# First chunk's last round reordered, and fourteen weight subtractions moved from VectorE to GpSimd

**Profile.** The page is one execution under the profiler, slowest core; times in us unless marked ns, Lnnn a source line. Parts: engine busy times, 40 slices in busy tenths (PEclk is TensorE's granted clock), DMA queues, the critical chain, the costliest instruction groups (busy, mean ns, idle before and its releaser), DMA issues.

```text
span 1057.4 us, 25185 instructions
## 1 busy us (share of the span) xinstructions
PE 1027.6 (97%) x10320; PEld 892.2 (84%) x10320; DVE 649.7 (61%) x1711; ACT 504.2 (48%) x1134; POOL 6.8 (1%) x34
## 2 busy tenths in 40 slices
PE   7889999999999999999999999999999999999998
PEld 6777778788878878888888888898999989899898
DVE  7999987888788878887876344342423424233332
ACT  6776656556565555556555434332423324233232
POOL 2000000000000000000000000000000000000000
PEclk9999999999999999999999999999999999999999
DMA  6641102111211212122200610001001010010000
GB/s 180 197 137 39 39 16 69 39 39 39 70 39 43 51 55 55 50 50 61 47 17 2 236 62 29 32 1 60 1 1 60 1 60 1 1 60 0 30 0 30
DMA packets 65695, 52.89 MB, mean 50 GB/s; under 512 B 29232, under 2 KB 58032, under 8 KB 65584
## 3 DMA queue, kind: packets, MB, share of 16 engines
q1 hardware_dynamic: 65152, 51.04, 16.4%
q10 hardware_dynamic: 432, 0.30, 0.1%
HBM read 41.88 MB, written 9.44 MB: 49 GB/s over the span
## 4 chain that ended last, share of the span: by engine, by line
PE 83%; DVE 9%; ACT 6%; issue 3%; POOL 0%; DVEq 0%; ACTq 0%; POOLq 0%
PE psum L793 24%; PE psum L795 24%; PE psum L794 24%; PE psum L630 3%; ACT rz L981 2%; PE psum L622 2%; PE psum L703 1%; PE psum L737 1%; PE psum L708 1%; DVE w_lo L1483 1%; DVE rd L1327 1%; PE psum L692 1%; PE psum L774 1%; DVE g_full L1495 1%; PE psum L778 1%
## 5 line engine op out<-in xcount | busy, mean ns | idle before, releaser
L956 ACT CAST g_hi<-g_full 128x512 fp32r<-128x512 f32 x120 | 74.5, 621 | 331.0 <-PE psum L795 193.9
L1483 DVE TENSOR_TENSOR g_lo<-g_full,g_hi 128x512 fp32r<-128x512 f32 x120 | 82.6, 688 | 209.3 <-ACT g_hi L956 209.3
L793 PE MATMUL psum<-x_hi,w_hi 128*128 128x512 f32 x432 | 172.9, 400 | 0.6 <-DVE state L1398 0.6
L794 PE MATMUL psum<-x_lo,w_hi 128*128 128x512 f32 x432 | 168.6, 390 | 0.2 <-issue 0.2
L795 PE MATMUL psum<-x_hi,w_lo 128*128 128x512 f32 x432 | 168.9, 391 | 0.0
L981 ACT ACTIVATE rz<-rd,head_mask 96x256 f32<-96x256 f32 x220 | 99.6, 501 | 20.2 <-DVE rd L1327 20.1
L793 PEld LDWEIGHTS psum<-x_hi,w_hi 128*128 128x128 f32 x432 | 81.6, 189 | 17.2 <-DVE state L1398 1.5
L795 PEld LDWEIGHTS psum<-x_hi,w_lo 128*128 128x128 f32 x432 | 81.4, 188 | 17.5
L794 PEld LDWEIGHTS psum<-x_lo,w_hi 128*128 128x128 f32 x432 | 81.7, 189 | 16.2 <-issue 0.6
L793 PE MATMUL psum<-g_hi,w_hi 128*128 128x512 f32 x216 | 84.5, 391 | 0.0
L795 PE MATMUL psum<-g_hi,w_lo 128*128 128x512 f32 x216 | 84.1, 389 | 0.0
(11 more groups left out here) (149 smaller groups left out, 2110.6 us busy)
## 6 DMA issues: line engine op xcount, KB each, us to landing
w_raw<-in_moe_w_out SPq DMA_DIRECT2D x7, 768.0 KB, 7.6
vt<-in_v SPq DMA_DIRECT2D x48, 96.0 KB
vn<-in_v SPq DMA_DIRECT2D x48, 96.0 KB, 2.6
x_scratch<-x_out SPq DMA_DIRECT2D x18, 256.0 KB, 2.3
x_in<-x_scratch SPq DMA_DIRECT2D x6, 768.0 KB, 4.8
out_y<-o_sb SPq DMA_DIRECT2D x5, 768.0 KB, 4.0
rt<-in_r SPq DMA_DIRECT2D x39, 96.0 KB
kt<-in_k SPq DMA_DIRECT2D x39, 96.0 KB
```

What stands on the lines that cost most here:

```text
L793: mm(o, a_hi, b_hi, start=first, stop=False, skip_group_check=True)
L794: mm(o, a_hi, b_lo, start=False, stop=False, skip_group_check=True)
L956: return nc.scalar.copy(hi, src).then_inc(ready, 1)
L1483: return tt(lo, src, hi.bitcast(F32), SUB).then_inc(ready, 1)
```

**Timings so far.**

- time, median of 3: 1059.41 us (1058.52 to 1061.77)
- profiled execution: 1059.08 us, span 1057.4 us
- TensorE busy: 1027.6 us (97%)
- VectorE busy: 649.7 us (61%)
- ScalarE busy: 504.2 us (48%)
- GpSimd busy: 6.8 us (1%)

**Task.**

```python
def _attn_ref(r, k, v, w, u):                 # 4 x 8 heads, 768 steps, 48 wide
    for t in range(S):
        cur = np.einsum('bhd,bhe->bhde', u[None] * kt, vt)
        y[:, :, t] = np.einsum('bhd,bhde->bhe', rt, state + cur)
        state = wt[:, :, :, None] * state + np.einsum('bhd,bhe->bhde', kt, vt)

x = attn.transpose(0, 2, 1, 3).reshape(3072, 384)
gate = 1.0 / (1.0 + np.exp(-(x @ w_gate)))    # 384 x 1536
x = (gate * (x @ w_val)) @ w_out              # 384 x 1536, 1536 x 384
h = np.maximum(x @ w_in, 0.0)                 # 384 x 2048
out = (h * h) @ w_out2                        # 2048 x 384
```

**Patch.** In the first chunk's last round VectorE splits the first two blocks of x before the remaining pair steps, and the third at the end; TensorE starts gate and val on the blocks it has, with the transposes for the next chunk between them. The third block of x and the early y use other PSUM banks. Of the 36 thirds of the first layer's weights, 14 get their low part from GpSimd, which starts each group when the near copies of a given round are under way. In the second chunk ScalarE does the high parts of three thirds in slot 5 and of one in each slot after it. ScalarE's first instruction is a sigmoid in place of a copy.

```diff
@@ -208,7 +208,7 @@
 
         psum = ctx.enter_context(nc.psum_tensor("psum", [P, 8, PSUM_COLS], F32))
         GATE, VAL, TR, FAR, MISC = 3, 4, 5, 6, 7
-        RF_EARLY, KG_EARLY, Y_EARLY = 1, 2, GATE
+        RF_EARLY, KG_EARLY, Y_EARLY = 1, 2, 0
         KV_EARLY = TB_EARLY = VAL
 
         def h_bank(f):
@@ -217,7 +217,7 @@
 
         def x_banks(c):
 
-            return (RF_EARLY, KG_EARLY, VAL) if isinstance(c, int) and c == 0 else (TR, VAL, MISC)
+            return (RF_EARLY, KG_EARLY, TR) if isinstance(c, int) and c == 0 else (TR, VAL, MISC)
         def far_64(b0, b1):
 
             return slice(128 * (b0 % 2), 128 * (b0 % 2) + 128 * (b1 - b0))
@@ -276,6 +276,7 @@
         w_in = [sem(f"w_in{i}") for i in range(PARTS * NQ)]
         whi_ready = sem("whi_ready")
         wlo_ready = sem("wlo_ready")
+        wlo_pool = sem("wlo_pool")
 
         gate_done = sem("gate_done")
         val_done = sem("val_done")
@@ -379,7 +380,7 @@
         def split_in_chunk(slot):
 
             i = PARTS * THIRDS + slot - FIRST_SPLIT_SLOT
-            return i if PARTS * THIRDS <= i < FIRST_SPLITS else None
+            return i if PARTS * THIRDS <= i < FIRST_SPLITS and i not in ON_POOL else None
 
         def splits_at_end(f, part):
 
@@ -390,6 +391,25 @@
             return []
 
         FIRST_SPLIT_SLOT = 5
+
+
+        POOL_LO = {1: (2,), 2: (5,), 3: (6, 7, 8), 4: (9, 10, 11), 5: (18, 19, 20), 6: (24, 25, 26)}
+        ON_POOL = [i for thirds in POOL_LO.values() for i in thirds]
+
+        def lo_counts(piece):
+
+            thirds = range(THIRDS * (piece + 1))
+            on_pool = sum(i in ON_POOL for i in thirds)
+            return len(thirds) - on_pool, on_pool
+
+        def hi_in_chunk(slot):
+
+            first = PARTS * THIRDS
+            if slot == FIRST_SPLIT_SLOT:
+                return range(first, first + THIRDS)
+            i = first + THIRDS + slot - FIRST_SPLIT_SLOT - 1
+            return range(i, i + 1) if slot > FIRST_SPLIT_SLOT and i < FIRST_SPLITS else range(0)
+
         X3_SPLIT_AT = 6
 
         def landed(i):
@@ -605,6 +625,15 @@
                                                      pattern=[[-2 * h * sign, 16 // h], [0, h]],
                                                      channel_multiplier=sign))
             assert done[0] == CONST_DONE
+
+            for n, thirds in POOL_LO.items():
+
+
+                pool.wait_ge(near.sem, near.after(n, 4 if n < G else 1))
+                for i in thirds:
+                    pool.wait_ge(whi_ready, i + 1)
+                    raw, hi, lo = third_of(i)
+                    nc.gpsimd.tensor_tensor(lo, raw, hi.bitcast(F32), ALU.subtract).then_inc(wlo_pool, 1)
 
 
 
@@ -789,30 +818,37 @@
                 pe.wait_ge(y_ready, (c + 1) * G)
                 transpose_x(c, 2)
 
+            def weights_split(piece):
+
+                by_dve, by_pool = lo_counts(piece)
+                pe.wait_ge(wlo_ready, by_dve)
+                at_least(pe, wlo_pool, by_pool)
+
             def three(o, a_hi, a_lo, b_hi, b_lo, first, last):
                 mm(o, a_hi, b_hi, start=first, stop=False, skip_group_check=True)
                 mm(o, a_hi, b_lo, start=False, stop=False, skip_group_check=True)
                 return mm(o, a_lo, b_hi, start=False, stop=last, skip_group_check=True)
 
-            def up(m, f, part):
+            def up(m, f, part, blocks=range(KC)):
 
 
                 if f > 0:
                     pe.wait_ge((sig_ready, g_ready)[part], m * F1 + f)
                 q, cols = f // QF, slice(f % QF * P, (f % QF + 1) * P)
                 if isinstance(m, int) and m == 0 and f % QF == 0:
-                    pe.wait_ge(wlo_ready, THIRDS * (PARTS * q + part + 1))
-                for c in range(KC):
+                    weights_split(PARTS * q + part)
+                for c in blocks:
                     if f == 0 and part == 0:
                         pe.wait_ge(xlo_ready, m * KC + c + 1)
                     last = three(psum[:, GATE + part, :], w1_hi[q][:, part, c, cols], w1_lo[q][:, part, c, cols],
                                  x_hi[:, c, :], x_lo[:, c, :], c == 0, c == KC - 1)
-                last.then_inc((gate_done, val_done)[part], 1)
+                if blocks[-1] == KC - 1:
+                    last.then_inc((gate_done, val_done)[part], 1)
 
             def down(m, f):
 
                 if isinstance(m, int) and m == 0 and f % QF == 0:
-                    pe.wait_ge(wlo_ready, THIRDS * PARTS * (f // QF + 1))
+                    weights_split(PARTS * (f // QF) + 2)
                 pe.wait_ge(glo_ready, m * F1 + f + 1)
                 for i in range(KC):
                     cols = slice(i * P, (i + 1) * P)
@@ -857,16 +893,24 @@
                         pe.wait_ge(td_ready, n + 2)
                         pe.wait_ge(kh_ready, n + 1)
                         key_value(n, n % 2, KV_EARLY)
+                up(0, 0, 0, (0,))
                 pe.wait_ge(ysm.sem, ysm.after(G - 1, 7))
                 pe.wait_ge(y_ready, G)
-                pe.wait_ge(sup.sem, sup.after(G - 2, 3))
+                pe.wait_ge(kh_ready, G)
                 transpose_x(0, 2)
                 transpose_next(G, MISC)
-
-            def chunk(c, m, last=False):
+                up(0, 0, 0, (1,))
+                pe.wait_ge(sup.sem, sup.after(G - 2, 3))
+                up(0, 0, 1, (0,))
+                open_chunk(1)
+                up(0, 0, 1, (1,))
+                up(0, 0, 0, (2,))
+                up(0, 0, 1, (2,))
+
+            def chunk(c, m, begun=False, last=False):
                 pe.wait_ge(td_ready, c * G + 1)
                 for g in range(G):
-                    for slot in range(SLOTS):
+                    for slot in range(2 if begun and g == 0 else 0, SLOTS):
 
                         if slot == 0 and g == 0:
                             open_chunk(c)
@@ -882,7 +926,7 @@
             stay_awake(TR, 12)
             first_chunk()
 
-            chunk(1, 0)
+            chunk(1, 0, begun=True)
             with pe.Fori(2, NC - 1) as c:
                 chunk(c, c - 1)
             chunk(NC - 1, NC - 2, last=True)
@@ -895,7 +939,7 @@
                 if f == 0:
                     pe.wait_ge(x3lo_ready, (t + 1) * KC)
                 if isinstance(t, int) and t == 0 and f % QF == 0:
-                    pe.wait_ge(wlo_ready, FIRST_SPLITS + THIRDS * (f // QF + 1))
+                    weights_split(NP1 + f // QF)
                 if isinstance(t, int) and t == 0 and h_bank(f) == VAL:
                     pe.wait_ge(g_ready, NC * F1)
                 at_least(pe, q_ready, t * F2 + f - 3 if f >= 3 else t * F2)
@@ -907,7 +951,7 @@
 
             def project(t, f, first_tile, at_end=False):
                 if first_tile and f % QF == 0:
-                    pe.wait_ge(wlo_ready, FIRST_SPLITS + THIRDS * (NR + f // QF + 1))
+                    weights_split(NP1 + NR + f // QF)
                 if first_tile and f == 0:
                     pe.wait_ge(x2_ready, NC * KC)
                 pe.wait_ge(qlo_ready, t * F2 + f + 1)
@@ -1159,8 +1203,8 @@
                 for g in range(G):
                     for slot in range(5 if g == 0 else 0, SLOTS):
                         feed(m, FPU * g + slot // 3, slot % 3)
-                        if first and split_in_chunk(g * SLOTS + slot) is not None:
-                            split_weights(split_in_chunk(g * SLOTS + slot))
+                        for i in hi_in_chunk(g * SLOTS + slot) if first else ():
+                            split_weights(i)
                         attention(c, g, slot, last)
                 for i in range(KC):
                     split_block(c, i)
@@ -1173,7 +1217,7 @@
             load_first(act, 1)
             act.wait_ge(const_ready, IDENT_DONE)
             act.wait_ge(clear_ready, 1)
-            copy(rz[2][:, 0, 0, 0:HALF], att[0:HD, 0, 0, 0:HALF])
+            nc.scalar.activation(rz[2][:, 0, 0, 0:HALF], att[0:HD, 0, 0, 0:HALF], ACT.Sigmoid)
             first_chunk()
             chunk(1, 0, first=True)
             for c in range(2, NC - 1):
@@ -1473,19 +1517,26 @@
                     result_in_blocks(dve, tt, n, 0, n, 0)
                     result_in_blocks(dve, tt, n, 0, n, 1)
                     near_weights_early(n)
+                    if n == G - 1:
+                        split_x(0, 0)
+                        split_x(0, 1)
                     ahead(*PAIR_STEPS[len(first):])
-                    if n > 0:
+                    if 0 < n < G - 1:
                         for i in range(3 * n - 3, 3 * n):
-                            weights_lo(i)
-                split_tile(0)
+                            if i not in ON_POOL:
+                                weights_lo(i)
+                split_x(0, 2)
 
             def split_lo(lo, src, hi, ready):
                 return tt(lo, src, hi.bitcast(F32), SUB).then_inc(ready, 1)
 
+            def split_x(c, i):
+                dve.wait_ge(xhi_ready, c * KC + i + 1)
```

(7 more changed lines are left out.)

**Predicted.** Before the steady part, the VectorE-ScalarE exchange was taken to bound the first chunk and VectorE's queue the second. Terms 1.2 + 1.3 + 3.4 = 5.9 us off 1059.4 gave 1053.5 us, range 1050 to 1057.5.

**After the run.** New time over old: 0.9958, so close to no change.

The changed kernel takes 1054.92 us (median of 5, 1054.06 to 1057.64), beside 1060.86 us for the kernel before (median of 5). The ratio is 0.9958, with an interval of 0.994 to 0.9975, so the kernel is 0.42% or 4.5 us faster. The two medians lie 5.9 us apart; this text goes by the ratio. The profiled execution took 1057.64 us, the longest of the five; its span is 1055.8 us. A later set of six executions of the changed kernel gives a ratio of 0.9954 (0.9936 to 0.9972).

What follows compares the result with a forecast made beforehand.

Steps and rivals of the forecast that it cites:

- Third term: Second chunk: nine thirds leave VectorE's queue, 5.7 us, giving back only TensorE's idle 1.48 and 1.91 us before two pair products, 3.4 us.
- First term: First chunk, rounds 1 and 2: one weight third less on VectorE in each, 0.63 us apiece, ends them about 1.2 us earlier.
- Second term: First chunk, round 3: three thirds leave VectorE and two x_lo blocks move ahead; the last ends at 72.73, 1.3 us earlier.
- Gate and val begun early: End of first chunk: gate and val start in gaps TensorE has anyway, follow the shift and add nothing of their own.
- The clock from 80 to 90 us: TensorE busy 8.23 of 10 us at granted clock 0.84, before any of the second chunk's nine thirds; counted as nothing.
- The sigmoid's table: Its load on ScalarE leaves a place where the next ScalarE work waited for VectorE; counted as nothing.
- The rival: GpSimd slow or slowing VectorE makes down's first weights late and stretches rounds, ending at about 1063 us; slower was given 0.04.

**Why the total was right while two of its terms were not.**

The forecast was 1053.5 us, 5.9 us less; measured were 1054.92 us beside 1060.86 us, a ratio of 0.9958, which is 4.5 us less. The sum was made of three terms. The two of the first chunk, 2.5 us together, came to next to nothing, and the third, 3.4 us, was too small by 0.6 to 1.8 us. That the total came near is in part luck: the terms missed in opposite ways.

The main cause of the gain is VectorE's time in the second chunk. With the nine thirds of the second chunk alone on GpSimd the kernel took 1054.66 us against 1059.24 us, a ratio of 0.9962, which is the whole gain. With no third on GpSimd and the rest of the change kept it took 1058.8 us, ratio 1.0, and the nine thirds are all that these two kernels differ in. From the first to the fourth round's pair products of the second chunk (TensorE's 96x128 products of rz and ks) it takes 78.65 to 79.57 us in the three profiled kernels without these nine thirds on GpSimd, and 74.33 to 74.68 us in the five profiles with them.

- **Third term, second chunk, VectorE's queue sets the rounds and gives back 3.4 us: right in mechanism, too small.** The step that failed is the count: nine thirds "can give back only what TensorE stands idle" before two of the pair products, 1.48 and 1.91 us. Measured are 4.0 to 5.2 us, out of 9 x 0.63 = 5.7. The two idle stretches are not the gain. In the changed kernel the first of them is still 1.45 us, with the nine thirds alone it is 0.44, and that round takes 25.80 and 25.79 us; without these thirds on GpSimd it takes 26.9 to 27.1. The stretch from the third to the fourth pair products, for which I counted nothing, gained 0.9 to 1.6 us: 0.6 us was clock, granted at 0.64 from 142 to 146 us after the gap of 1.91 us in the kernel before. The rest is there without any such dip, where TensorE waits 0.58 us for VectorE in the middle of that stretch.
- **First term, one third less in each of rounds 1 and 2 of the first chunk, 1.2 us: wrong.** I took a third moved to GpSimd as 0.63 us off VectorE. In round 1 two thirds took 1.83 us while GpSimd subtracted, three took 1.89 us before: 0.06 us were saved. In round 2 two took 1.39 us, but part of the near copies before them began 0.3 us later, and about 0.2 us were saved. With GpSimd writing zeros and reading nothing, the two of round 1 took 1.29 us, and from that round to the next it took 14.76 us in place of 15.30.
- **Second term, the last round's end 1.3 us earlier: wrong.** With the old order and all fourteen thirds on GpSimd, VectorE's two pair products took 0.82 and 1.32 us beside GpSimd in place of 0.35 and 0.25. That is 1.54 us of the 1.8 freed, and the low part of the last block of x ended at 74.03 us, as before (74.06). With the five thirds of the first chunk alone on GpSimd the kernel was 1.1 us faster, ratio 0.9992 (0.9981 to 1.0003), which is not clear of nothing.
- **Gate and val begun early, nothing of its own: right.** With no third on GpSimd and the new order kept the ratio was 1.0. TensorE ran ahead and then waited 1.06 us for VectorE's product of gate and val (g_full).
- **The clock from 80 to 90 us, nothing: right.** The dip there is absent both with no third on GpSimd (ratio 1.0) and in the changed kernel, and the round behind it takes 26.9 us with it and 27.1 without.
- **The sigmoid's table, nothing:** not tried alone; it is part of the kernel with no third on GpSimd, whose ratio was 1.0.
- **The rival, GpSimd slow or slowing VectorE:** both halves exist in the first chunk, but not at the price named, 1063 us. A subtraction takes 1.27 to 1.29 us on GpSimd, twice VectorE's 0.63, and none came late: TensorE waits for none of them in any profile.

Why the same offload pays in the second chunk: there GpSimd works beside the near copies, which read PSUM. Eight of them took 2.59 us beside three GpSimd subtractions and 2.57 us without, the four plain copies from PSUM after them 1.24 us both times. With GpSimd writing zeros, the span from the first to the fourth pair products was 74.56 us, no less than with subtractions, so they cost VectorE nothing that counts there. In the first chunk GpSimd's time is longer than the near copies left (1.12 us), and VectorE goes on to operations on two SBUF tiles. The Trainium skill says in "SBUF — State Buffer", section "Who interferes with whom", that a VectorE instruction with two SBUF inputs contends with a GpSimd instruction that reads SBUF and not with one that only writes it. With that rule the traces agree: 1.83 us beside the subtraction, 1.29 us beside the zeroing, and no change for the two subtractions of x that read PSUM (1.28 us beside GpSimd and without it) or for the reduction (1.15 us).

In the two profiles of the changed kernel the first pair products come late, at 87.4 and 88.6 us against 85.6, with two stretches in which TensorE waits for nothing that the profile shows and a clock of 0.5 to 0.75 after them. These two executions took 1056.26 and 1057.64 us, over their medians of 1055.08 and 1054.92. The run with the nine thirds alone has one such gap and starts them at 85.9 us, yet its median, 1054.66 us, is the same within the intervals. So the medians show no such loss, though their intervals leave room for a microsecond of it. Its cause stays open.

**What to carry to other kernels.**

In these runs work moved to GpSimd freed VectorE only where VectorE meanwhile read PSUM or a single SBUF tile; put GpSimd's start and its whole duration under such operations, and look at VectorE's durations next to it, not only at the count of instructions that left: five thirds moved in the first chunk took 0.8 us off VectorE's busy time, nine in the second 5.3 us. An engine that starts early ahead of the queue that feeds it only moves its wait: ask which engine's queue ends last, here VectorE's. Where a queue sets the length of a round, what a shorter queue is worth is not the idle time before one product of another engine; measure from a round to the next, here 0.9 to 2.5 us for three thirds less. A half-clock stretch after a gap counts only for what the engine would not have waited anyway, here 0.6 us of 1.4.

**What the runs showed of the hardware that was not expected.**

- A VectorE product of 128x96 that takes 0.25 us alone took 1.32 us beside GpSimd's subtractions, and ended 0.1 us after one of them did, in two kernels: it looks held until GpSimd's instruction ends, not slowed in proportion.
- TensorE stood still for 1.7 to 2.2 us, waiting for nothing that the profile shows, at the same two places of the first chunk, in both profiles of the changed kernel and in the one where GpSimd writes zeros. Right after it the granted clock fell to 0.5 to 0.77 for a few microseconds, although TensorE was then busy 4.64 to 5.00 of 5 us. In the kernel before a gap of 1.91 us at the first of the two places had full clock behind it. No run tells what makes the gap or when the clock follows it. The same holds of TensorE's waits for other engines: behind the gap of 1.91 us before the third pair products the clock fell to 0.64 over 4 us, and behind those of 2.14 and 1.45 us in the kernel with no third on GpSimd it stayed at 1.00.
